# Attention products in 64-column halves of the array, with x computed turned

**Profiler page.** How to read it: one execution, slowest core, us unless ns; L and a number is a source line. 1 busy time by engine, 2 the same in 40 slices (tenths; PEclk the granted TensorE clock), 3 DMA queues, 4 the chain that set the end, 5 groups by cost and what they waited for, 6 DMA issues and landing times. The chain is left out here.

```text
span 961.7 us, 18400 instructions
## 1 busy us (share of the span) xinstructions
PE 907.4 (94%) x5117; PEld 757.2 (79%) x5118; DVE 327.9 (34%) x445; ACT 310.7 (32%) x548; POOL 451.9 (47%) x438
## 2 busy tenths in 40 slices
PE   8999997689999999999999966999999999999993
PEld 5999994568888888888888734888888888888883
DVE  4655536770000015100002577035510367342500
ACT  1211121233443343434343302233333333333331
POOL 5222222353445345534454633455655566565653
PEclk9999998589999999999999977999999999999997
DMA  8666531671011014310111315143531356252300
GB/s 309 228 216 215 206 130 44 235 234 35 33 44 44 24 42 138 107 33 33 44 41 45 118 43 176 47 131 120 151 106 36 95 162 188 75 151 69 99 32 21
DMA packets 29249, 103.35 MB, mean 107 GB/s; under 512 B 5242, under 2 KB 5402, under 8 KB 26672
## 3 DMA queue, kind: packets, MB, share of 16 engines
q1 hardware_dynamic: 16416, 71.51, 22.8%
q0 software_dynamic: 9216, 25.26, 7.8%
q10 hardware_dynamic: 3600, 6.36, 2.0%
HBM read 87.38 MB, written 20.45 MB: 112 GB/s over the span
## 5 line engine op out<-in xcount | busy, mean ns | idle before, releaser
L1039 DVE CAST w_hi<-stage 128x1024 f32 (+1 forms) x84 | 74.3, 884 | 490.3 <-PE ps L447 417.6
L471 PE MATMUL ps<-w_hi,h_hi 128*128 x432 | 176.3, 408 | 5.8 <-POOL h_lo L728 5.5
L471 PE MATMUL ps<-w_lo,h_hi 128*128 x432 | 171.5, 397 | 0.0
L471 PE MATMUL ps<-w_hi,h_lo 128*128 x432 | 171.5, 397 | 0.0
L721 POOL TENSOR_TENSOR x_lo<-x_full,x_hi 128x512 fp32r<-128x512 f32 x58 | 76.6, 1320 | 192.2 <-ACT x_full L594 192.1
L447 PE MATMUL ps<-w_hi,x_hi 128*128 x432 | 143.3, 413 | 1.9 <-ACT x_hi L593 1.7
L1041 DVE TENSOR_TENSOR w_lo<-stage,w_hi 128x1024 f32 (+1 forms) x88 | 138.8, 1580 | 11.1 <-DVE w_hi L1039 1.7
L447 PE MATMUL ps<-w_hi,x_lo 128*128 x432 | 138.7, 402 | 3.4 <-POOL x_lo L721 3.4
L447 PE MATMUL ps<-w_lo,x_hi 128*128 x432 | 138.5, 402 | 0.0
L728 POOL TENSOR_TENSOR h_lo<-h_full,h_hi 128x512 fp32r<-128x512 f32 x108 | 137.7, 1302 | 1.1
L598 ACT ACTIVATE h_sb<-ps 128x1024 f32<-128x1024 f32 x54 | 55.4, 1026 | 214.8 <-PE ps L447 214.8
(11 more groups left out here) (147 smaller groups left out, 1066.3 us busy)
## 6 DMA issues: line engine op xcount, KB each, us to landing
stage<-weights SPq DMA_DIRECT2D x88, 512.0 KB, 4.1
qkv_sb<-qkv SPq DMA_DIRECT2D x20, 1024.0 KB, 5.1
x_rows<-x_sb ACTq DMA_DIRECT2D x24, 256.0 KB, 2.4
qkv_sb<-qkv SPq DMA_DIRECT2D x4, 768.0 KB, 4.6
decay_sb<-decay SPq DMA_DIRECT2D x1, 774.0 KB, 8.5
xg<-y_rows,gather_idx POOLq DMA_INDIRECT x31, 3.5
xg<-x_rows,gather_idx POOLq DMA_INDIRECT x29, 3.4
out<-y_sb,scatter_idx POOLq DMA_INDIRECT x28, 2.8
```

Source lines behind the costliest of these rows:

```text
L471: mm = pe.matmul(ps[:, O_BANK], h[:, f * P:(f + 1) * P], w[:, bass.ds(off + (KD * FF + f * DM), DM)], start=(f == 0 and first), stop=(f == ...
L1039: v.tensor_copy(w_hi[:, cols], raw).then_inc(whi_ready, 1)
```

**Timings so far.**

| what | value |
|---|---|
| time, median of 3 | 961.02 us (960.28 to 963.53) |
| the profiled execution: its span | 961.7 us |
| TensorE (PE) busy in the span | 907.4 us, 94% |
| weight loads (PEld) busy | 757.2 us, 79% |
| ScalarE / VectorE / GpSimd busy | 310.7 / 327.9 / 451.9 us |
| TensorE's granted clock from 0 to 150 us | 1.00 of full speed (2.4 GHz) |
| DMA engines' busy share, 15 to 20 us | 0.87, at 315 GB/s |
| DMA engines' busy share, 90 to 100 us | 0.58, at 210 GB/s |

**Computes.**

```python
# attention: B=4, H=8, S=768, D=64; gamma depends on the head
for t in range(S):
    state = gamma * state + einsum('bhd,bhe->bhde', k[:, :, t], v[:, :, t])
    y[:, :, t] = scale * einsum('bhd,bhde->bhe', q[:, :, t], state)
# mixture (twice; the first adds a bias of the modality to the logits)
logits = x @ w_gate + modality_bias[modality_id]
e_idx = argmax(logits)
out[mask] = gate_w[mask] * (relu(x[mask] @ w1[e]) @ w2[e])
```

**Change tried.** In the product with v, v becomes the stationary operand (64 columns of one head) and the scores move, so that the output of a pair's two heads lands on partitions 0 to 63 and 64 to 127 of one 128-column block: x comes out turned, with its features on partitions. The product with the state swaps its operands too (the state's 128 x 128 block is stationary) and is issued ahead, in a function of its own. The state's update is done one head at a time, each into its half of the partitions, and no longer computes the off-diagonal blocks. ScalarE copies the turned x to `xT` (now two buffers), the router reads that at once, and TensorE turns `xT` back into rows for `x_sb` and the store. In TensorE's order the router's product of t-2 moves ahead of the attention of t-1.

```diff
         state = early("state", [P, B, PAIRS, P])
         state_d = early("state_d", [P, PAIRS, P])
         x_sb = early("x_sb", [P, 2, DM])
-        xT = early("xT", [P, DM])
+        xT = early("xT", [P, 2, DM])
 
         def dec(name):
             a, b = DECAY_AT[name]
...
 
 
         ps = ctx.enter_context(nc.psum_tensor("ps", [P, 8, 512], F32))
-        A_BANK, Y_BANK, S_BANK, XT_BANK, LG_BANK = 0, 3, 4, 5, 6
+        A_BANK, Y_BANK, S_BANK, X_ROWS_BANK, LG_BANK = 0, 3, 4, 5, 6
         PRE_BANK, TOT_BANK, SLOT_BANK = 0, 1, 2
         H_BANK, HT_BANK, X_BANK, O_BANK, YT_BANK, LG2_BANK = 0, 2, 4, 5, 6, 7
         STILL_BANK = 7
...
                                        qkv_sb[r, b, 0, p * P:(p + 1) * P], start=True, stop=True)
                 mm.then_inc(a_ready, 1)
 
+            def carry_in(c, b):
+
+                t = c * B + b
+                pe.wait_ge(qd_ready, t + 1)
+                wait(pe, xT_ready, t)
+                if isinstance(c, int) and c == 0:
+                    return
+                pe.wait_ge(state_ready, t - (B - 1))
+                for p in range(PAIRS):
+                    pe.matmul(ps[:, Y_BANK, p * P:(p + 1) * P], state[:, b, p], qd_sb[:, b % 2, p],
+                              start=(p == 0), stop=False)
+
             def attend(c, b):
 
                 t = c * B + b
                 pe.wait_ge(at_ready, t + 1)
-                pe.wait_ge(qd_ready, t + 1)
                 fresh = isinstance(c, int) and c == 0
-                if not fresh:
-                    pe.wait_ge(state_ready, t - (B - 1))
-                wait(pe, x_ready, t)
                 for p in range(PAIRS):
                     cols = slice(p * P, (p + 1) * P)
-                    if not fresh:
-                        pe.matmul(ps[:, Y_BANK, cols], qd_sb[:, b % 2, p], state[:, b, p], start=True, stop=False)
                     for hh in range(2):
-                        h = 2 * p + hh
-                        mm = pe.matmul(ps[:, Y_BANK, h * D:(h + 1) * D], at_sb[:, b % 2, h],
-                                       qkv_sb[:, b, 2, h * D:(h + 1) * D], start=fresh, stop=(fresh or hh == 1))
+                        h, half = 2 * p + hh, slice(hh * D, (hh + 1) * D)
+                        mm = pe.matmul(ps[half, Y_BANK, cols], qkv_sb[:, b, 2, h * D:(h + 1) * D], at_sb[:, b % 2, h],
+                                       start=(fresh and p == 0), stop=(p == PAIRS - 1))
                 mm.then_inc(y_ready, 1)
                 if is_last(c):
                     return
                 pe.wait_ge(kd_ready, t + 1)
                 wait(pe, state_ready, t)
                 for p in range(PAIRS):
-                    cols = slice(p * P, (p + 1) * P)
-                    mm = pe.matmul(ps[:, S_BANK, cols], kd_sb[:, b % 2, cols], qkv_sb[:, b, 2, cols],
-                                   start=True, stop=True)
+                    for hh in range(2):
+                        h, half = 2 * p + hh, slice(hh * D, (hh + 1) * D)
+                        own = slice(h * D, (h + 1) * D)
+                        mm = pe.matmul(ps[half, S_BANK, p * D:(p + 1) * D], kd_sb[:, b % 2, own],
+                                       qkv_sb[:, b, 2, own], start=True, stop=True)
                 mm.then_inc(upd_ready, 1)
 
             def router(bank, turned, cols):
...
 
             def turn_x(c, b):
                 t = c * B + b
-                pe.wait_ge(x_ready, t + 1)
+                pe.wait_ge(xT_ready, t + 1)
+                wait(pe, x_ready, t)
                 if isinstance(t, int) and t == 0:
                     pe.wait_ge(ident_in, 16)
                 for k in range(KD):
-                    mm = pe.transpose(ps[:, XT_BANK, k * P:(k + 1) * P], x_sb[:, b % 2, k * P:(k + 1) * P], ident)
-                mm.then_inc(xT_turned, 1)
+                    mm = pe.transpose(ps[:, X_ROWS_BANK, k * P:(k + 1) * P], xT[:, b % 2, k * P:(k + 1) * P], ident)
+                mm.then_inc(x_turned, 1)
 
             def route_x(c, b):
                 t = c * B + b
-                pe.wait_ge(xT_ready, t + 1)
                 wait(pe, lg_added, t)
                 if isinstance(t, int) and t == 0:
                     pe.wait_ge(gates_in, 16)
-                router(LG_BANK, xT, slice(0, E)).then_inc(lg_ready, 1)
+                router(LG_BANK, xT[:, b % 2], slice(0, E)).then_inc(lg_ready, 1)
 
             def tile(c, b):
 
...
                 c2, b2 = (c, b - 2) if b >= 2 else (c - 1, b + B - 2)
                 if not (first and b < 2):
                     turn_x(c2, b2)
+                    route_x(c2, b2)
                 if not (first and b < 1):
+                    carry_in(c1, b1)
                     attend(c1, b1)
-                if not (first and b < 2):
-                    route_x(c2, b2)
 
             pe.wait_ge(still_ready, 1)
             keep_clock(WARM_START)
...
                     tile(c, b)
             for b in range(B):
                 tile(C - 1, b)
+            carry_in(C - 1, B - 1)
+            attend(C - 1, B - 1)
             turn_x(C - 1, B - 2)
-            attend(C - 1, B - 1)
             route_x(C - 1, B - 2)
             turn_x(C - 1, B - 1)
             route_x(C - 1, B - 1)
...
         def _(act):
             act.dma_start(fixed_sb[:, 0:P], fixed[:, 0:P]).then_inc(ident_in, 16)
 
-            def turned_x(c, b):
-                t = c * B + b
-                act.wait_ge(xT_turned, t + 1)
-                nc.scalar.activation(xT, ps[:, XT_BANK], ACT.Copy).then_inc(xT_ready, 1)
-
-            def keep_x(c, b):
+            def keep_xT(c, b):
 
                 t = c * B + b
                 act.wait_ge(y_ready, t + 1)
+                wait(act, lg_ready, t - 1)
+                nc.scalar.activation(xT[:, b % 2], ps[:, Y_BANK], ACT.Copy).then_inc(xT_ready, 1)
+
+            def keep_x(c, b):
+
+                t = c * B + b
+                act.wait_ge(x_turned, t + 1)
 
                 half = b // 2
                 wait(act, x_out[b % 2], (c * (B // 2) + half) * 16)
-                nc.scalar.activation(x_sb[:, b % 2], ps[:, Y_BANK], ACT.Copy).then_inc(x_ready, 1)
+                nc.scalar.activation(x_sb[:, b % 2], ps[:, X_ROWS_BANK], ACT.Copy).then_inc(x_ready, 1)
                 act.wait_ge(x_ready, t + 1)
                 act.dma_start(x_rows[at(c * P + b * S, P)], x_sb[:, b % 2]).then_inc(x_out[b % 2], 16)
 
...
                 c1, b1 = (c, b - 1) if b >= 1 else (c - 1, B - 1)
                 c2, b2 = (c, b - 2) if b >= 2 else (c - 1, b + B - 2)
                 if not (first and b < 2):
-                    turned_x(c2, b2)
+                    keep_x(c2, b2)
                 if not (first and b < 1):
-                    keep_x(c1, b1)
+                    keep_xT(c1, b1)
 
             for b in range(B):
                 tile(0, b)
             with act.Fori(1, C) as c:
                 for b in range(B):
                     tile(c, b)
-            turned_x(C - 1, B - 2)
+            keep_xT(C - 1, B - 1)
+            keep_x(C - 1, B - 2)
             keep_x(C - 1, B - 1)
-            turned_x(C - 1, B - 1)
 
             def exps(m, tiles):
                 act.wait_ge(shifted, m + 1)
...
                 for hh in range(2):
                     r = slice(hh * D, (hh + 1) * D)
                     ins = v.tensor_tensor(state[r, b, :, r], state_d[r, :, r],
-                                          ps[r, S_BANK].rearrange("p (a n) -> p a n", n=P)[:, :, r], ALU.add)
+                                          ps[r, S_BANK, 0:PAIRS * D].rearrange("p (a n) -> p a n", n=D), ALU.add)
                 ins.then_inc(state_ready, 1)
 
             def add_bias(c, b):
```

More of the change, by code:

```diff
@@ L198, in program @@
         x_out = [sem(f"x_out{i}") for i in range(2)]
-        xT_turned = sem("xT_turned")
+        x_turned = sem("x_turned")
         xT_ready = sem("xT_ready")
@@ L535, in _ @@
             act.dma_start(fixed_sb[:, 0:P], fixed[:, 0:P]).then_inc(ident_in, 16)
-            def turned_x(c, b):
+            def keep_xT(c, b):
                 t = c * B + b
-                act.wait_ge(xT_turned, t + 1)
-                nc.scalar.activation(xT, ps[:, XT_BANK], ACT.Copy).then_inc(xT_ready, 1)
+                act.wait_ge(y_ready, t + 1)
+                wait(act, lg_ready, t - 1)
+                nc.scalar.activation(xT[:, b % 2], ps[:, Y_BANK], ACT.Copy).then_inc(xT_ready, 1)
             def keep_x(c, b):
                 t = c * B + b
-                act.wait_ge(y_ready, t + 1)
+                act.wait_ge(x_turned, t + 1)
                 half = b // 2
                 wait(act, x_out[b % 2], (c * (B // 2) + half) * 16)
-                nc.scalar.activation(x_sb[:, b % 2], ps[:, Y_BANK], ACT.Copy).then_inc(x_ready, 1)
+                nc.scalar.activation(x_sb[:, b % 2], ps[:, X_ROWS_BANK], ACT.Copy).then_inc(x_ready, 1)
                 act.wait_ge(x_ready, t + 1)
```

**Effect.** Faster: a run takes 2.4% less time than it did.

| | before | after |
|---|---|---|
| time, median of 4 runs each | 960.99 us | 937.93 us (936.35 to 940.35) |
| ratio, 95% interval | | 0.9755 [0.9727, 0.9783] |
| span of the profiled execution | 961.7 us | 934.5 us |
| TensorE busy | 907.4 us | 881.5 us |
| end of the last router product of the attention | 152.34 us | 129.85 us |

What follows compares the result with a forecast made beforehand. TensorE's matmul records were taken to bound the attention; 0.51 us less a tile gave 8.2 us in 16 middle tiles, plus 2.8 in the last four and about 1 in the first: 12.0 us, forecast 948.5, range 943.5 to 957.5.

Steps and rivals of the forecast that it cites:

- what binds: Attention stage: TensorE sets the time, busy 10.00 of 10 us, so a tile costs what its matmul records cost.
- DVE's logit add of the tile before: Router moved behind scores and turn: runs 1.48 us after the update's slot, needs this add, ready after 1.43; just fits.
- the price of a record in column halves: Product with v and update: 0.068 us a record as in row halves; 1.79 to 1.09 us, 0.90 to about 1.09.
- one term per product: Each tile: product with v falls to 1.09 us, update rises to 1.09 at most, others unchanged; 0.51 us less.
- their old prices: Router and product with the state: records kept, so 0.99 us and 0.23 us for two records stay.
- the first four tiles: Start of the attention: perhaps 1 of their 2.0 us gained, since loads bind there.
- The sixteen middle tiles: Middle of the attention: 0.51 us less a tile, 8.2 us in all.
- what follows: Last four tiles of the attention, which have no update: 0.70 us less each, 2.8 us in all.
- The stronger rival: Column halves do not overlap: records stay 0.112 us, update doubles to 1.79, near 979 us; chance of slower 0.07.

**Why the prediction was wrong in size, though right in direction.**

**The main cause of the gain.** TensorE set the pace of the attention before and still does (busy for all of each 10 us window from 30 us to 120 us, in both), and a tile now costs it 4.96 us in place of 6.04; the attention's last product ends 22.5 us earlier, of 23.1 us in the medians. The product with v went from 1.76 to 0.82 us a tile and the state update from 0.90 to 0.67, because two 64-column halves of the array work at the same time. With the same records issued one half after the other the kernel took 950.9 us in place of 937.9, and while only one half had work a record cost 0.11 us, as much as a whole-array record before. The Trainium skill, "TensorEngine Tiling (Array Packing)", Key Properties, says that different tiles of the array can load weights and multiply in parallel. The traces agree, at 0.051 us a record in alternating halves against 0.11 in one.

**Right: what binds.** The prediction took matmul records as the whole price of a tile, and the tile's sum of them is its period, before and after. It also said that the router, moved ahead, would just find DVE's logit add of the tile before done. In three tiles of four it does, with the add ending 0.05 us before the router's loads; in the fourth it waits 0.09 us.

**Wrong: the price of a record in column halves.** This is the step that failed. The prediction read 0.068 us from the scores, 1.09 us for 16 records in alternating row halves, and gave that price to the product with v and to the update, 1.09 us each. They measured 0.82 and 0.67. Together that is 0.69 us less than forecast; the router took 0.10 less and the product with the state 0.19 more, which gives the 0.60 us by which the tile's 4.96 lies under the 5.56 that the forecast's lines add up to. Two things were mixed in the 0.068:

- *A passage at the end.* Within the scores the weight loads come at 0.055 us a record; 0.2 us of the 1.09 is the passage from halves to the whole array behind them. The product with v has another product in column halves behind it and pays none of this: 16 x 0.051 = 0.82. With a whole-array update or the router put behind it, the same 16 records took 1.02 us. The product with the state, eight whole-array records, would take 0.90 us at 0.112 each and takes 1.10 with halves behind it. Moving the router between the two products, with every record kept, made the kernel 947.5 us. The Trainium skill, "TensorEngine Tiling (Array Packing)", Key Properties, says that a change of tiling mode drains TensorE. The runs agree that each such change costs time. What it costs goes by the columns that move in the last product ahead of it: 0.20 us where 128 move, 0.15 where 64 do (the product with v of the kernel before, 0.59 us in place of 0.44 once the update behind it was in halves), and 0.10 where 8 do (the router, 0.99 us in place of 0.89). With 64 columns moving in place of 128 the scores' own passage fell by 0.05 us.
- *A part by size.* The forecast gave the two products the price of the scores, whose two operands both have 128 columns, though the update has 64 in both. With the moving operands of the product with v and of the scores cut to 64 columns, the product with v fell from 0.82 to 0.46 us, 0.029 a record, while the scores, still with 128 stationary columns, only went from 1.09 to 1.04. The wider operand sets the price. So 16 update records are 0.46 us of work and 0.15 of passage to the row halves behind them, and not 1.09. That is the 0.61 to 0.62 us that the update took wherever the product with v, with its 128 moving columns, did not stand right ahead of it; in the changed kernel it does, the update's first records still come at that product's pace, and the update takes 0.67.

**Wrong: the terms are not separate.** The forecast added one term per product. The update in halves alone, on the kernel before, gained 0.14 us a tile (959.1 us, 3.0 less); taken out of the changed kernel it cost 0.62 us a tile (950.9 us, about 11 to 13 more). The difference is whether its neighbour has the same shape. The router and the product with the state, which the prediction left at their old prices, moved by -0.10 and +0.19 us for the same reason: each has another neighbour behind it.

**Half right in its reason: the first four tiles.** The prediction put their gain at 1 us, half of what a tile's saving would give, because loads bind there. They gave 1.7 us net. A load binds only the first of them: TensorE waits for the load of tile 1 in both kernels (2.15 and 2.29 us), and that tile starts 0.3 us later in the changed one. The other three gained 2.0 us, and what held them back was DVE: it does 2.3 us of preparations for the routing during tile 2, and TensorE, now faster, waits 1.70 us for it at tile 3, where it had waited 0.23.

**The sum by stretches.** The sixteen middle tiles gave 17.1 us where the forecast had 8.2, what follows 3.7 where it had 2.8, and the first four 1.7 net where it had 1: 22.5 us in place of 12.0. 8.9 of the 10.5 us missed are the middle tiles'. The stronger rival, that column halves would not overlap and the kernel would end near 979 us, is refuted by the same rows.

**Left open.** The medians of the kernels with the order by halves, with the whole update and with the router in between lie 13.0, 12.9 and 9.6 us over the changed kernel's. From the scores of tile 1 to the end of the last router product they took 11.1, 11.2 and 6.1 us longer than its 117.56. The remaining 1.7 to 3.5 us lie ahead of tile 1 and behind the attention and were not traced. That the passage goes by the moving columns is an edit's result for the scores alone; for the other lines it is read off groups that differ in more than that. The passage from column halves to row halves was only read off as well (0.62 - 0.46 us), and not isolated.

**What to carry to other kernels.**

A rate read off a group of matmuls contains what stands behind the group: take the spacing inside the group for the records, and add a passage of 0.1 to 0.2 us, more where more columns move, wherever the array goes between halves and the whole. Put products that use the same halves next to each other and alternate between the halves, and make the wider of the two operands narrow, since that one is paid for. When the binding engine gets a fifth faster, look for one-time work of another engine in the warm-up tiles; it can turn into a wait at once.

**What the runs showed of the hardware that was not expected.**

- TensorE takes records of an idle column half ahead of their program order: with one half's eight records issued first, the other half started 0.49 us in, as the first half started its sixth load, and matmuls of the update on the lower half started before the last matmuls of the product with v on the upper half, which stand ahead of them in the program. So a bad order cost 0.49 us a tile and not the 1.1 expected.
- 128 moving columns and 128 stationary ones cost the same: within a group in alternating halves a record of the product with v (128 moving, 64 stationary) takes 0.055 us (0.051 over its 16, as the first pair is shorter), one of the scores (128 and 128) 0.055, and one with 64 of each 0.029.
- A matmul's own line can grow by 0.2 us (0.82 to 1.02) through nothing but the line behind it, and the size of that goes by the line's own moving columns: 0.20 us for 128, 0.15 for 64, 0.10 for 8.
